# First two heads' decay masks built on VectorE, powers on GpSimd, and a new order of steps and loads at the start

**Profiler page.** How to read it: one execution, slowest core, us unless ns; L and a number is a source line. 1 busy time by engine, 2 the same in 40 slices (tenths; PEclk the granted TensorE clock), 3 DMA queues, 4 the chain that set the end, 5 groups by cost and what they waited for, 6 DMA issues and landing times.

```text
span 514.3 us, 7905 instructions
## 1 busy us (share of the span) xinstructions
PE 491.5 (96%) x2931; PEld 423.0 (82%) x2935; DVE 247.4 (48%) x430; ACT 204.6 (40%) x318; POOL 47.7 (9%) x51
## 2 busy tenths in 40 slices
PE   5899995899999999999999999999999999999995
PEld 2788882689999999999888888888888888888884
DVE  2665667466543543534543554454554344454332
ACT  1344430475442524333444443344443344443331
POOL 5122213610000000000000000300000030000003
PEclk9699997799999999999999999999999999999999
DMA  5898721993324242424322233332233242220002
GB/s 165 186 362 276 242 65 47 318 371 119 143 82 164 82 160 84 141 104 137 109 82 83 82 110 130 121 132 83 82 106 133 89 159 87 83 82 1 0 1 83
DMA packets 48624, 65.38 MB, mean 127 GB/s; under 512 B 4944, under 2 KB 32592, under 8 KB 48592
## 3 DMA queue, kind: packets, MB, share of 16 engines
q1 hardware_dynamic: 39984, 55.09, 32.5%
q0 software_dynamic: 1920, 6.29, 3.4%
q10 hardware_dynamic: 6688, 3.56, 2.3%
HBM read 58.12 MB, written 6.29 MB: 125 GB/s over the span
## 4 chain that ended last, share of the span: by engine, by line
PE 87%; DMA 4%; SPq 3%; DVE 3%; POOL 1%; issue 1%; ACT 0%; POOLq 0%; DVEq 0%; ACTq 0%
PE ps L974 13%; PE ps L972 13%; PE ps L973 13%; PE ps L940 13%; PE ps L942 13%; PE ps L941 13%; PE ps L871 2%; PE ps L828 2%; PE ps L859 2%; SPq L263 1%; PE ps L855 1%; DMA w_raw<-in_moe_w 1%; PE ps L839 1%; DMA kv_in<-in_kv 1%; PE ps L879 1%
## 5 line engine op out<-in xcount | busy, mean ns | idle before, releaser
L713 DVE TENSOR_TENSOR w_lo<-w_raw,w_hi 128x1024 fp32r<-128x1024 f32 x80 | 94.7, 1222 | 66.8 <-ACT w_hi L454 66.7
L940 PE MATMUL ps<-x_hi,w_hi 128*128 128x512 f32 (+2 forms) x320 | 120.0, 375 | 1.5 <-DVE x_lo L727 1.0
L942 PE MATMUL ps<-x_hi,w_lo 128*128 128x512 f32 (+2 forms) x320 | 119.4, 373 | 0.0
L941 PE MATMUL ps<-x_lo,w_hi 128*128 128x512 f32 (+2 forms) x320 | 119.3, 373 | 0.0
L454 ACT ACTIVATE w_hi<-w_raw 128x1024 fp32r<-128x1024 f32 x80 | 80.6, 1052 | 55.6 <-PE ps L974 50.9
L784 DVE SCALAR_TENSOR_TENSOR gated<-relu,ps 128x512 f32<-128x512 f32 x48 | 33.0, 687 | 101.2 <-ACT relu L518 100.3
L518 ACT ACTIVATE relu<-ps,half 128x512 f32<-128x512 f32 x48 | 33.0, 687 | 117.7 <-PE ps L942 117.7
L972 PE MATMUL ps<-w_hi,h_hi 128*128 128x512 f32 x192 | 75.6, 394 | 0.0
L974 PE MATMUL ps<-w_hi,h_lo 128*128 128x512 f32 x192 | 75.4, 393 | 0.0
L973 PE MATMUL ps<-w_lo,h_hi 128*128 128x512 f32 x192 | 74.9, 390 | 0.0
L940 PEld LDWEIGHTS ps<-x_hi,w_hi 128*128 128x128 f32 x320 | 60.1, 188 | 10.2 <-issue 1.4
(11 more groups left out here) (127 smaller groups left out, 486.1 us busy)
## 6 DMA issues: line engine op xcount, KB each, us to landing
w_raw<-in_moe_w SPq DMA_DIRECT2D x32, 512.0 KB, 4.4
w_raw<-in_moe_w_in SPq DMA_DIRECT2D x24, 512.0 KB, 3.3
w_raw<-in_moe_w_out SPq DMA_DIRECT2D x24, 512.0 KB, 5.0
qk_in<-in_qk SPq DMA_DIRECT2D x16, 384.0 KB, 5.2
kv_in<-in_kv SPq DMA_DIRECT2D x16, 384.0 KB, 5.1
x_scratch<-xo ACTq DMA_DIRECT2D x16, 192.0 KB, 3.8
mask<-powers SPq DMA_DIRECT2D x8, 64.0 KB, 5.0
cst<-in_cst ACTq DMA_DIRECT2D x1, 404.0 KB, 5.3
```

What stands on the lines that cost most here:

```text
L713: dve.tensor_tensor(w_lo[:, p % 2, part, :], w_raw[:, p % 4, part, :], w_hi[:, p % 2, part, :].bitcast(F32), ALU.subtract).then_inc(s_wlo, 1)
L940: pe.matmul(bank_out, sh_, mh_, start=(z == 0), stop=False)
L941: pe.matmul(bank_out, sh_, ml_, start=False, stop=False)
L942: ins = pe.matmul(bank_out, sl_, mh_, start=False, stop=(z == len(pairs) - 1))
```

**Timings so far.**

| what | value |
|---|---|
| median of 3 executions | 515.99 us (515.92 to 516.91) |
| profiled execution: its own time | 516.2 us |
| profiled execution: span | 514.3 us |
| TensorE matmul busy | 491.5 us (96%) |
| VectorE busy | 247.4 us (48%) |
| ScalarE busy | 204.6 us (40%) |
| GpSimd busy | 47.7 us (9%) |
| TensorE share of the chain that ended last | 87% |

**Computes.**

```python
# q, k, v: [2, 8, 768, 64]; lam: [8], 0.97 to 0.99; block = 64
Dmask = np.where(rel >= 0, lam[:, None, None] ** rel[None, :, :], 0.0)   # rel = i - j
lam_pow = lam[:, None, None] ** (pos[None, :, None] + 1)
lam_block = lam ** block
for b in range(nb):
    intra = np.einsum('bhic,bhjc->bhij', qb, kb) * Dmask[None]
    intra = np.einsum('bhij,bhjd->bhid', intra, vb)
    inter = np.einsum('bhid,bhde->bhie', qb * lam_pow[None], kv_state)
    out[:, :, sl] = intra + inter
    rev_pow = lam[:, None, None] ** (block - 1 - pos[None, :, None])
    kv_state = lam_block[None, :, None, None] * kv_state + np.einsum('bhsd,bhse->bhde', kb * rev_pow[None], vb)
# then: x = attention output [1536, 512]; logits = x @ w_gate + bias[modality];
# out[rows of expert e] = gate * (relu(x @ w1[e]) @ w2[e]); last: h = x @ w_in; (h * clip(h + 3, 0, 6) / 6) @ w_out
```

**Modification.** The masks of heads 0 and 1 no longer come by DMA: VectorE builds them by seven doublings from an anti-diagonal identity that is loaded with the decays. GpSimd builds the table of powers in VectorE's place, and its clearing of two tiles moves behind step 7. The two halves of a pair are now steps that follow each other, so the second pair's masks are wanted at step 2 instead of step 1. The decays (now 99 KB, with the identity) are SyncE's first load; ScalarE's queue issues the first kv_in load in place of the decays and the constants, which move to SyncE between later masks. TensorE starts with 8 filler products instead of 13 and has 4 more in each of the first two steps.

```diff
@@
 
         early = ExitStack()
         powers = sb("powers", [P, NPAIR, 2 * P], stack=early)
-        lam_row = sb("lam_row", [P, NPAIR], stack=early)
+        lam_c = sb("lam_c", [P, DH + P + NPAIR + 2], stack=early)
+        anti = lam_c[:, 0:DH + P]
+        lam_row = lam_c[:, DH + P:DH + P + NPAIR]
+        lam_sq = sb("lam_sq", [P, 7, 2], stack=early)
+        dbl = sb("dbl", [P, 2, 2, DH + P], stack=early)
         mask = sb("mask", [P, H, P], stack=early)
         qk_in = sb("qk_in", [P, 4, 2, CW], stack=early)
         kv_in = sb("kv_in", [P, 4, NCH, 2, P], stack=early)
@@
         s_mod = sem("s_mod")
         s_lam = sem("s_lam")
         s_pw = sem("s_pw")
+        s_dbl = sem("s_dbl")
+        s_pad = sem("s_pad")
         s_msk = [sem(f"s_msk{p}") for p in range(NPAIR)]
         s_ini = sem("s_ini")
         s_end = sem("s_end")
@@
             return not isinstance(count, int) or count > 0
 
         def step_of(n):
-            return n // 8, 2 * (n // 4 % 2) + n % 2, n // 2 % 2
+            return n // 8, n // 2 % 4, n % 2
 
         def states_before(n):
-            return 20 * (n // 4) + (0, 6, 12, 16)[n % 4]
+            return 10 * (n // 2) + 6 * (n % 2)
+
+        def mask_ready(eng, pair):
+
+            if pair:
+                eng.wait_ge(s_msk[pair], 32)
+            else:
+                eng.wait_ge(s_dbl, 3 * 7 - 1)
 
         def one(pair, size=1):
             return bass.ds(pair, size)
@@
                 sp.dma_start(mask[:, h, :], bass.AP(row.tensor, row.offset, [row.ap[0], [1, P], [1, P]]))\
                     .then_inc(s_msk[h // 2], 16)
 
+            sp.dma_start(lam_c[:, :], lam).then_inc(s_lam, 16)
             load_qk(0)
-            load_kv(0)
             load_qk(1)
+            load_kv(1)
             sp.wait_ge(s_pw, 9)
-            load_mask(0)
-            load_mask(1)
-            load_kv(1)
             load_mask(2)
             load_mask(3)
             load_qk(2)
             load_kv(2)
+            load_mask(4)
+            load_mask(5)
+            sp.dma_start(cst[:, :], cst_in).then_inc(s_cst, 16)
+            sp.dma_start(wg[:, :, :], w_gate.rearrange("(c p) e -> p c e", p=P)).then_inc(s_sml, 16)
             load_qk(3)
             load_kv(3)
-            sp.dma_start(wg[:, :, :], w_gate.rearrange("(c p) e -> p c e", p=P)).then_inc(s_sml, 16)
-            for h in range(4, H):
-                load_mask(h)
+            load_mask(6)
+            load_mask(7)
             sp.dma_start(mod_raw[:, :, :], mod_id.rearrange("(t p) w -> p t w", p=P)).then_inc(s_mod, 16)
             sp.dma_start(biases[:, :, :], mod_bias.rearrange("m e -> (m e)").partition_broadcast(P)
                          .rearrange("p (m e) -> p m e", m=2)).then_inc(s_mod, 16)
@@
         def _(pool):
             pool.memset(zeros[:, :], 0.0).then_inc(s_zero, 1)
             pool.memset(half6[:, :], 0.5).then_inc(s_ini, 1)
-            pool.memset(st[:, :, :, :], 0.0).then_inc(s_ini, 1)
-            pool.memset(x_hi[:, :, SLOT + T:XW].bitcast(F32), 0.0).then_inc(s_end, 1)
-            pool.memset(x_lo[:, :, SLOT + T:XW].bitcast(F32), 0.0).then_inc(s_end, 1)
+            pool.memset(powers[:, :, 0:P - 1], 0.0)
+            pool.memset(powers[:, :, P - 1:P], 1.0).then_inc(s_pw, 1)
+            pool.wait_ge(s_lam, 16)
+            pool.tensor_copy(powers[:, :, P], lam_row).then_inc(s_pw, 1)
+            for b in range(7):
+                n = 1 << b
+                pool.wait_ge(s_pw, b + 2)
+                pool.tensor_tensor(powers[:, :, P + n:P + 2 * n], powers[:, :, P:P + n],
+                                   powers[:, :, P + n - 1:P + n].to_broadcast([P, NPAIR, n]), ALU.mult).then_inc(s_pw, 1)
             def decayed_queries(n):
                 m = n % 2
                 pool.wait_ge(s_qk[n % 4], 16 * (n // 4 + 1))
@@
 
             for n in range(NH):
                 decayed_queries(n)
+                if n == 7:
+                    pool.memset(x_hi[:, :, SLOT + T:XW].bitcast(F32), 0.0).then_inc(s_end, 1)
+                    pool.memset(x_lo[:, :, SLOT + T:XW].bitcast(F32), 0.0).then_inc(s_end, 1)
 
             pool.wait_ge(s_cst, 16)
             pool.wait_ge(s_til, 1)
@@
         @block.scalar
         def _(act):
             act.sem_inc(s_oh1, 4)
-            act.dma_start(lam_row[:, :], lam).then_inc(s_lam, 16)
-            act.dma_start(cst[:, :], cst_in).then_inc(s_cst, 16)
-            act.wait_ge(s_ini, 2)
+            act.dma_start(kv_in[:, 0, :, :, :], kv[0, 0, 0]).then_inc(s_kv[0], 16)
+            act.wait_ge(s_ini, 1)
             act.activation(warm[:, :], half6[:, :], ACTF.Exp)
 
             def decayed_keys(n):
                 m, pair = n % 2, step_of(n)[1]
                 act.wait_ge(s_kv[n % 4], 16 * (n // 4 + 1))
-                act.wait_ge(s_msk[pair], 32)
+                mask_ready(act, pair)
                 if n >= 2:
                     act.wait_ge(s_a, n - 1)
                 for hh in range(2):
@@
                 dve.wait_ge(s_r, chain[0])
 
 
-            dve.memset(powers[:, :, 0:P - 1], 0.0)
-            dve.memset(powers[:, :, P - 1:P], 1.0).then_inc(s_pw, 1)
+            dve.memset(dbl[:, :, :, :], 0.0).then_inc(s_pad, 1)
+            dve.memset(st[:, :, :, :], 0.0).then_inc(s_pad, 1)
+            dve.wait_ge(s_pad, 2)
             dve.wait_ge(s_lam, 16)
-            dve.tensor_copy(powers[:, :, P], lam_row[:, :]).then_inc(s_pw, 1)
             for b in range(7):
-                n = 1 << b
-                dve.wait_ge(s_pw, b + 2)
-                dve.tensor_tensor(powers[:, :, P + n:P + 2 * n], powers[:, :, P:P + n],
-                                  powers[:, :, P + n - 1:P + n].to_broadcast([P, NPAIR, n]), ALU.mult).then_inc(s_pw, 1)
+                rate = lam_sq[:, b - 1, :] if b else lam_c[:, DH + P + NPAIR:DH + P + NPAIR + 2]
+                if b:
+                    dve.wait_ge(s_dbl, 3 * b - 2)
+                if b < 6:
+                    dve.tensor_tensor(lam_sq[:, b, :], rate, rate, ALU.mult).then_inc(s_dbl, 1)
+                for hh in range(2):
+                    had = dbl[:, (b - 1) % 2, hh, :] if b else anti
+                    to = dbl[:, b % 2, hh, DH:DH + P] if b < 6 else mask[:, hh, :]
+                    if b:
+                        dve.wait_ge(s_dbl, 3 * b - 1 + hh)
+                    dve.scalar_tensor_tensor(to, had[:, DH - (1 << b):DH + P - (1 << b)], rate[:, hh:hh + 1],
+                                             had[:, DH:DH + P], ALU.mult, ALU.add).then_inc(s_dbl, 1)
             dve.wait_ge(s_pw, 9)
-
-            dve.wait_ge(s_ini, 2)
             sh = [P, NT, E]
 
             def token_biases():
@@
                 dve.wait_ge(s_sco, n + 1)
                 if n >= 2:
                     dve.wait_ge(s_o, n - 1)
-                if n < 2 or n in (4, 5):
-                    dve.wait_ge(s_msk[pair], 32)
+                if n < 8 and n % 2 == 0:
+                    mask_ready(dve, pair)
                 for hh in range(2):
                     dve.tensor_tensor(am[:, m, :, hh, :], ps[:, BA + 2 * m + hh, 0:CW].rearrange("p (c i) -> p c i", c=NCH),
                                       mask[:, 2 * pair + hh:2 * pair + hh + 1, :].to_broadcast([P, NCH, P]), ALU.mult)\
@@
                 pair, half = step_of(n)[1:]
                 dve.wait_ge(s_a, n + 1)
                 for c in range(NCH - half):
-                    to, tc = (n % 4, c + 1) if c < NCH - 1 else ((n + 2) % 4, 0)
+                    to, tc = (n % 4, c + 1) if c < NCH - 1 else ((n + 1) % 4, 0)
                     if c == 0 and n >= 4:
                         dve.wait_ge(s_o, n - 3)
-                    if c == NCH - 1 and n >= 2:
-                        dve.wait_ge(s_o, n - 1)
+                    if c == NCH - 1 and n >= 3:
+                        dve.wait_ge(s_o, n - 2)
                     for hh in range(2):
                         rows = slice(hh * DH, (hh + 1) * DH)
                         fresh = ps[rows, BU, c * P + hh * DH:c * P + (hh + 1) * DH]
@@
                     pe.matmul(ps[:, bank, :], zeros[:, 0:P], zeros[:, :], start=True, stop=True)
 
             pe.wait_ge(s_zero, 1)
-            keep_warm(13)
+            keep_warm(8)
 
             def scores(n):
                 m = n % 2
@@
             for t in range(NH + 2):
                 if t < NH:
                     scores(t)
+                    if t < 2:
+                        keep_warm(4)
                     state_products(t)
                 if 0 <= t - 1 < NH:
                     outputs(t - 1)
@@
     T, D = B * S, H * DH
     E = inputs["moe_w_gate"].shape[1]
     qk, kv = attention_layout(inputs["q"], inputs["k"], inputs["v"])
-    lam = np.repeat(np.asarray(inputs["lam"]).reshape(H // 2, 2).T, DH, axis=0)
+    lam = np.asarray(inputs["lam"])
+    lam = np.concatenate([np.zeros((P, DH), np.float32), np.eye(P, dtype=np.float32)[::-1],
+                          np.repeat(lam.reshape(H // 2, 2).T, DH, axis=0), np.tile(lam[:2], (P, 1))], axis=1)
```

**After the run.** Faster: a run takes 0.61% less time than it did.

| what | before | after |
|---|---|---|
| median of 13 executions each | 516.35 us (515.36 to 518.84) | 513.65 us (512.22 to 515.17) |
| ratio | 1 | 0.9939 (0.9924 to 0.9954) |
| profiled execution: span | 514.3 us | 510.6 us |
| router logits' first addition starts | 75.14 us | 72.08 us |

The ratio is 3.15 us of 516.35 (2.4 to 3.9); the two medians themselves differ by 2.70 us, and the text goes by the ratio. By the two traces 3.06 us are won by the end of attention, and there already by the fifth step (step 0 is the first): its state products start at 25.59 us instead of 28.64. The other 0.6 us between the two spans lie behind the logits, where seven profiles of this study differ by as much among themselves.

A forecast was written before the change was run, and what follows sets the result against it. The prediction took the start of attention, through SyncE's queue to the fifth step's keys and values, as the bound. Two masks less (2.2 us), equal loads exchanged, 0.2 us back: 2.0 us won, 513.9 us, range 511.8 to 516.1.

The forecast's parts named there:

- The sum by the queue: SyncE's queue ahead of the fifth step's keys: two mask transfers and one keys-and-values load leave, constants join; 2.0 us won.
- 2.2 us for two mask transfers less: SyncE's queue: about 1.1 us a mask, read from the transfer engines' slices of 0.8 us; 2.2 us for two.
- 0.2 us back for slower powers and a larger load of decays: Start of the queue: GpSimd's powers let masks go near 7.27 us or a few tenths later, decays' load larger; 0.2 us lost.
- a load of 384 KB against one of 404 KB: SyncE's queue: the leaving keys-and-values load and the arriving constants cost alike, 1.2 us each at 330 GB/s.
- A microsecond won there reaches the end only if those keys land earlier: Start of attention: the chain of waits ends in the fifth step's keys and values, landing at 27.76 us before the change.
- Step 0's masks by 8 us, about 5 us earlier: Step 0, key scaling at 12.72 us before: seven VectorE doublings give masks by 8 us; TensorE then waits at the fifth step.
- The rival, an idle TensorE whose clock falls,: Ahead of the fifth step: TensorE idles, its clock falls, GpSimd's powers hold the queue 1 or 2 us longer; 517.5 us; slower 0.09.

**Why the prediction was right, and where it was not.**

**Main cause.** The masks of heads 0 and 1 left the transfer queue and came sooner: the fifth step's keys and values landed 3.0 us earlier, and step 0's state products began 2.4 us earlier. With these two masks fetched by transfer again, and everything else of the change kept, the kernel is at 0.9989 (0.9969 to 1.0009) of the one before; with them on VectorE it is at 0.9939 (0.9924 to 0.9954). So 2.6 of the 3.15 us won hang on that one part (give or take 1.3 us by the two intervals). The rest (powers on GpSimd, the new place of the loads, the order of steps, the filler products) gives about 0.5 us, which the interval does not tell from nothing; the old order of steps alone, put back, leaves 0.9944 (0.9923 to 0.9966).

**Time and direction.** Forecast 513.9 us, 2.0 us won; measured 513.65 us, by the ratio 3.15 us won. That the time came so close is in part luck: the forecast counted the transfer queue alone, left out the second path below, and misjudged two terms of the queue in opposite directions.

**The sum by the queue: right in kind, a third too small.** The prediction counted 2.2 us for two mask transfers less and gave 0.2 us back for slower powers and a larger load of decays. The path from the powers to the issue of the fifth step's keys became 2.4 us shorter (15.49 to 13.07 us). But the two mask transfers are worth more than the 2.2 us of the sum: with them put back into the changed kernel the same path took 16.23 us, and with two copies of them that nobody reads 16.38, that is 3.2 to 3.3 us longer. So the rest of the new queue, where the sum set a load of 384 KB against one of 404 KB, must cost some 0.8 us; that is a difference, no run tried it. The 0.2 us went the other way: the decays landed at 3.61 us instead of 4.06, although the load grew from 2 to 99 KB, and the powers were done 0.2 us earlier (7.08 instead of 7.27), though their seven steps took 3.11 us on GpSimd against 1.85 on VectorE, because the decays were there sooner and the copy ahead of them took 0.19 us instead of 1.27. And the keys then landed in 4.57 us instead of 5.00. Together 2.4 + 0.2 + 0.4, the 3.05 us by which the fifth step's products moved.

**"A microsecond won there reaches the end only if those keys land earlier": half of it.** The prediction took the keys of the fifth step as the only path and the earlier step 0 as worth nothing by itself. The keys were needed, but they were not enough. In the trace before, TensorE waited only 0.25 us for them: its own row of steps, started late by step 0's masks and run at a granted clock of 0.50 from 12 to 20 us, was almost as long. Had that row stayed as it was, a shorter queue would have won 0.25 us at that point by this trace; no run shows that alone. With the masks made 3.3 us later on VectorE and the queue untouched, the kernel went back to 0.9982 (0.9965 to 0.9999), 2.2 us of the gain lost, and the fifth step waited for no transfer any more. With two idle mask transfers put into the queue and step 0 left early, it went to 0.9978 (0.9940 to 1.0016); there the times alone do not exclude that nothing was lost, but in the trace the fourth step's keys were scaled 3.2 us later, TensorE idled for them, and the logits came 3.5 us later. Either half taken away loses about 2 us of 3.15, both together 2.6: two paths side by side, of which the longer counts. The prediction read the chain of waits, which names only the one that ended last, and did not read the 0.25 us next to it.

**Step 0's masks by 8 us, about 5 us earlier: 2.2 us off.** They were done at 10.20 us, and step 0's keys were scaled from 10.30 us on instead of 12.72, 2.4 us earlier. The first three doublings take 0.60 us each on VectorE, later ones 0.86, 0.97 and 1.42 us, beside GpSimd's powers and decayed queries. It did not cost the end anything in this kernel: the fifth step still waited 0.71 us for its keys.

**The rival, an idle TensorE whose clock falls,** did not come about ahead of the fifth step: there the granted clock of the changed kernel is 1.00, from 16 us on, where before it was 0.50 up to 20 us. It fell earlier, to 0.61 and 0.54 between 12 and 16 us, after TensorE had waited 3.71 us for step 0's scaled keys (5.52 us before). So the earlier masks also gave back some of the clock. TensorE's row of steps became 3.5 us shorter, 2.4 by the earlier start and 1.1 on the way; how much of the 1.1 is the clock, and how much the moved filler products, no run separates. The clock alone does not make the gain: with the queue lengthened by two mask transfers it was 1.00 up to 22 us, and still the router's logits came at 75.58 us (75.14 before, 72.08 after). There TensorE idled at the fourth step, and the granted clock was 0.50 from 24 to 26 us.

**Left open.** Moving two small loads out of the queue of the old kernel gave 0.9981 (0.9964 to 0.9997), but the keys came only 0.9 us earlier by it, so it does not show how much a shorter queue alone would have given. How the remaining 0.5 us are shared among the other parts was not tried.

**What to carry to other kernels.**

Before a gain on the chain of waits is booked, look at how long the waiting engine was idle at the point where the chain leaves it: 0.25 us of idle time says that a second path is that close behind, and that both must become shorter. A small transfer is to be priced by the time that it holds the transfer engines, not by its bytes: the transfers of two masks, 64 KB each, lengthened the queue's path here by 3.2 us, while two loads of 384 KB at the 330 GB/s of the slices take 2.4 us. When a producer moves to another engine, count what it frees there and what then runs beside it.

**What the runs showed of the hardware.**

**The first masks crept, later ones did not.** Each mask reads 128 overlapping rows of 512 bytes out of a single partition of the table. While only such packets were under way, at the first masks, the engines moved 26 to 27 GB/s at 65% busy, against 320 to 420 GB/s in the slices of loads from memory at their full rate. The transfers of the changed kernel from 8.8 to 10.0 us, then from 13.75 to 14.15:

```profile
DMA packets 60, 0.03 MB, mean 26 GB/s; under 512 B 0, under 2 KB 60, under 8 KB 60
...
DMA packets 146, 0.08 MB, mean 200 GB/s; under 512 B 16, under 2 KB 141, under 8 KB 146
```

The Trainium skill, "Advanced Engine Details and Errata", section "DMA Bandwidth Details", gives each of the 16 ports into the on-chip memory 27.2 GB/s and ties it to 8 partitions; the 26 and 27 GB/s of the first masks agree with that. The second stretch does not: its 125 packets of 512 bytes belong to the third pair's masks, and 64 KB in 0.40 us are 160 GB/s, about three times what the two partitions that they read could give at that rate. The measurement decides: 27 GB/s is no fixed price of such a transfer. What set it in the first stretch, no run shows.

**VectorE and GpSimd slow each other.** The timeline of the changed kernel, VectorE's doublings:

```profile
5.04 0.60 DVE L590 SCALAR_TENSOR_TENSOR dbl<-dbl,lam_sq 128x128 f32<-128x128 f32 x2
...
8.25 1.42 DVE L590 SCALAR_TENSOR_TENSOR dbl<-dbl,lam_sq 128x128 f32<-128x128 f32 x2
9.60 0.60 DVE L590 SCALAR_TENSOR_TENSOR mask<-dbl,lam_sq 128x128 f32<-128x128 f32 x2
```

and GpSimd's work beside them:

```profile
7.20 2.06 POOL L364 TENSOR_TENSOR qsT<-qk_in,powers 128x384 f32<-128x384 f32 x2
```

The same pair of operations takes 1.42 us while GpSimd multiplies until 9.26 us, and 0.60 us right after. In the kernel before, a VectorE copy of 4 columns started at 4.08 us and took 1.27 us, until a GpSimd clearing of 1.43 us ended at 5.33; with the two small loads moved in that kernel the same copy started at 3.92 us, took 1.43 us and so ended at 5.35 again. The Trainium skill, "SBUF — State Buffer", section "Who interferes with whom", says that a VectorE instruction with two inputs in that memory contends with a GpSimd instruction that reads it, and that a copy in its two-port mode blocks, or is blocked, for a whole instruction; both lengths agree with that. No run here takes GpSimd's work away to prove it, but one takes VectorE's: without the doublings on VectorE the same seven steps of powers took GpSimd 2.62 us instead of 3.11, and the pair of decayed queries 1.94 instead of 2.06.
